# Second stage of a fused attention and two-layer expert kernel: ScalarE puts a copy of the first block product into the bank in which three others accumulate

**Profiler page.** One profiled execution on the slowest core, in us unless ns is written; L12 is line 12 of the kernel. 1 busy time (PEld: TensorE's weight loads), 2 busy tenths in 40 slices (PEclk: granted clock), 3 DMA queues, 4 the chain that ended last, 5 costly groups with the idle time before them and its releaser, 6 DMA issues.

```text
span 2125.6 us, 34922 instructions
## 1 busy us (share of the span) xinstructions
PE 2084.3 (98%) x12100; PEld 1918.4 (90%) x12100; DVE 1469.2 (69%) x2620; ACT 641.0 (30%) x1439; POOL 470.6 (22%) x445
## 2 busy tenths in 40 slices
PE   8889999999999999999999999999999999999999
PEld 8779999999988889999898999989898989888897
DVE  8997544554567875666666666666667888888887
ACT  7752221222232222222222222222223333333332
POOL 6632000000121111111111111111123333333331
PEclk9999999999999999999999999999999999999999
DMA  6400100000000101110110111011013112121121
GB/s 198 130 30 10 50 30 0 30 20 10 0 20 21 40 22 38 39 39 20 39 39 20 39 39 39 20 39 39 21 40 114 64 59 79 59 72 66 59 79 60
DMA packets 69871, 97.62 MB, mean 46 GB/s; under 512 B 4544, under 2 KB 43456, under 8 KB 69824
## 3 DMA queue, kind: packets, MB, share of 16 engines
q1 hardware_dynamic: 69824, 97.03, 13.6%
HBM read 92.29 MB, written 4.72 MB: 46 GB/s over the span
## 4 chain that ended last, share of the span: by engine, by line
PE 91%; DVE 6%; ACT 1%; issue 1%; DMA 0%; DVEq 0%; SPq 0%; ACTq 0%
PE ps L620 19%; PE ps L622 19%; PE ps L621 19%; PE ps L696 11%; PE ps L698 11%; PE ps L697 11%; PE ps L544 1%; PE ps L577 1%; ACT expo L798 1%; DVE act_lo L1190 1%; DVE row_max L1058 1%; DVE w_lo L1258 0%; DVE acc L1311 0%; DVE acc L1356 0%; PE ps L540 0%
## 5 line engine op out<-in xcount | busy, mean ns | idle before, releaser
L1313 DVE SCALAR_TENSOR_TENSOR acc<-ps,prob,acc 128x512 f32<-128x512 f32 x528 | 382.3, 746 | 131.2 <-PE ps L622 131.1
L696 PE MATMUL ps<-x,w_hi 128*128 128x384 f32 x1344 | 453.6, 337 | 5.4 <-DVE u_c L1278 3.5
L620 PE MATMUL ps<-w_hi,h_hi 128*128 128x512 f32 x1152 | 450.2, 391 | 5.3 <-DVE acc L1313 5.3
L698 PE MATMUL ps<-x,w_lo 128*128 128x384 f32 x1344 | 451.3, 336 | 0.0
L622 PE MATMUL ps<-w_hi,h_lo 128*128 128x512 f32 x1152 | 451.0, 392 | 0.0
L621 PE MATMUL ps<-w_lo,h_hi 128*128 128x512 f32 x1152 | 450.9, 391 | 0.0
L697 PE MATMUL ps<-x,w_hi 128*128 128x384 f32 x1344 | 450.4, 335 | 0.0
L457 POOL TENSOR_TENSOR w_sum<-w_raw 128x256 f32<-128x256 f32 x64 | 48.1, 752 | 1044.2 <-DMA w_raw<-w 1044.2
L696 PEld LDWEIGHTS ps<-x,w_hi 128*128 128x128 f32 x1344 | 252.8, 188 | 18.9 <-issue 8.0
L620 PEld LDWEIGHTS ps<-w_hi,h_hi 128*128 128x128 f32 x1152 | 216.9, 188 | 49.5 <-issue 4.5
L622 PEld LDWEIGHTS ps<-w_hi,h_lo 128*128 128x128 f32 x1152 | 216.9, 188 | 45.6
(11 more groups left out here) (130 smaller groups left out, 3028.0 us busy)
## 6 DMA issues: line engine op xcount, KB each, us to landing
w_raw<-w SPq DMA_DIRECT2D x128, 512.0 KB, 3.8
v_t<-v_win SPq DMA_DIRECT2D x16, 384.0 KB, 4.5
k_t<-kT SPq DMA_DIRECT2D x16, 288.0 KB, 3.0
q_pad<-qT SPq DMA_DIRECT2D x32, 144.0 KB, 3.9
result<-acc SPq DMA_DIRECT2D x5, 768.0 KB, 3.6
w_raw<-w_gate SPq DMA_DIRECT2D x6, 512.0 KB, 3.6
w_raw<-w_val SPq DMA_DIRECT2D x6, 512.0 KB, 4.6
w_raw<-w_out SPq DMA_DIRECT2D x6, 512.0 KB, 5.6
```

Of the source, the lines that this page charges most:

```text
L620: nc.tensor.matmul(dst, wh, xh, start=(m == 0), stop=False)
L696: nc.tensor.matmul(dst, hi, x_hi, start=(opens and c == 0), stop=False, skip_group_check=True)
L698: last = nc.tensor.matmul(dst, lo, x_hi, start=False, stop=(c == HALF_D - 1), skip_group_check=True)
L1313: nc.vector.scalar_tensor_tensor(out=o, in0=y, scalar=weight, in1=o, op0=ALU.mult, op1=ALU.add).then_inc(o_free, 1)
```

**Old kernel.**

- median of 3 runs: 2127.3 us (2126.01 to 2128.45)
- the profiled execution: 2127.39 us, span 2125.6 us
- granted TensorE clock, mean: 0.994 of full
- TensorE busy: 2084.3 us, 98% of the span
- VectorE busy: 1469.2 us, 69%
- ScalarE busy: 641.0 us, 30%
- chain that ended last: TensorE 91%, VectorE 6%, ScalarE 1%

**Task.**

```python
for e in range(E):                     # N, D, E, F = 2304, 512, 8, 1024
    h = np.maximum(x @ w1[e], 0.0)
    ye = h @ w2[e]
    out += P[:, e:e + 1] * ye          # P: routing weights, normalized 8 times over rows and columns
```

**Change tried.** Two of the seven products change places (S1 by T1_ now comes second, S2 by T2_ third), and S2 by T2_ no longer opens its bank but accumulates. ScalarE copies the first product from bank 0 into bank 1 (`seeded`), and the third, fifth and seventh product accumulate there. ScalarE copies the second product (`y_c22`) and the third sum (`u2_c12`) to SBUF; VectorE makes two sums where it made five. The last of the four blocks is read from bank 1 directly. One matmul by the identity into bank 1 comes ahead of the stage, once.

```diff
--- before.py
+++ after.py
@@ -62,9 +62,9 @@
 B11, B21, B22, T4, T1_, T2_, T3 = range(OPS)
 X_ORDER = (T1_, T2_, B21, B22, T3, T4, B11)
 
-PRODUCTS = ((A11, B11, 0, True), (S2, T2_, 1, True), (S1, T1_, 2, True), (A12, B21, 0, False),
+PRODUCTS = ((A11, B11, 0, True), (S1, T1_, 2, True), (S2, T2_, 1, False), (A12, B21, 0, False),
             (S3, T3, 1, False), (S4, B22, 2, False), (A22, T4, 1, False))
-P1, P6, P5, C11, U3, C12, C21 = range(1, OPS + 1)
+P1, P5, U2, C11, U3, C12, C21 = range(1, OPS + 1)
 OUT_BANK, ROUTE_BANK = 3, 7
 FPE = F2 // FU
 FPS = E * FPE
@@ -144,7 +144,6 @@
         w1_lo = [at(f"w1_lo{s}", o, [P, OPS, HALF_D, P], F32R) for s, o in enumerate((146176, 130048))]
         w2_hi = [at(f"w2_hi{s}", o, [P, FC, D], F32R) for s, o in enumerate((153344, 163584))]
         w2_lo = [at(f"w2_lo{s}", o, [P, FC, D], F32R) for s, o in enumerate((157440, 167680))]
-        p1_c21 = at("p1_c21", 137216, [P, TS])
         u2_c12 = at("u2_c12", 161536, [P, TS])
         y_c22 = at("y_c22", 171776, [P, TS])
         logit_t = at("logit_t", 122880, [P, N])
@@ -209,8 +208,11 @@
         w2_hi_ready = sem("w2_hi_ready")
         w2_ready = sem("w2_ready")
         prod_ready = sem("prod_ready")
-        p1_copied = sem("p1_copied")
-        sum_ready = sem("sum_ready")
+        seeded = sem("seeded")
+        p5_copied = sem("p5_copied")
+        u2_copied = sem("u2_copied")
+        c22_ready = sem("c22_ready")
+        c12_ready = sem("c12_ready")
         h_hi_ready = sem("h_hi_ready")
         h_ready = sem("h_ready")
         o_ready = sem("o_ready")
@@ -680,16 +682,16 @@
                     if not (isinstance(k, int) and k == 0):
                         if (a, b) == (A11, B11):
                             pe.wait_ge(h_ready, 4 * k - 3)
-                        elif (a, b) == (S2, T2_):
-                            pe.wait_ge(sum_ready, 5 * k)
-                    if (a, b) == (A12, B21):
-                        pe.wait_ge(p1_copied, k + 1)
+                        elif (a, b) == (S1, T1_):
+                            pe.wait_ge(c12_ready, k)
+                    if (a, b) == (S2, T2_):
+                        pe.wait_ge(seeded, k + 1)
                     elif (a, b) == (S3, T3):
-                        pe.wait_ge(sum_ready, 5 * k + 1)
+                        pe.wait_ge(u2_copied, k + 1)
                     elif (a, b) == (S4, B22):
-                        pe.wait_ge(sum_ready, 5 * k + 2)
+                        pe.wait_ge(p5_copied, k + 1)
                     elif (a, b) == (A22, T4):
-                        pe.wait_ge(sum_ready, 5 * k + 3)
+                        pe.wait_ge(c22_ready, k + 1)
                     for c in range(HALF_D):
                         hi, lo = w1_hi[slot][:, a, c, :], w1_lo[slot][:, a, c, :]
                         x_hi, x_lo = x2[:, pair_slot, b, 0, c, :], x2[:, pair_slot, b, 1, c, :]
@@ -738,6 +740,7 @@
                                  start=True, stop=True).then_inc(cols_summed, 1)
 
             pe.wait_ge(gv_free, GV_FREE0 + 2 * NT1 * U1)
+            nc.tensor.matmul(ps[:, 1, 0:TS], ident[:], acc[:, 0:TS], start=True, stop=True)
             pe.wait_ge(x2_ready, OPS)
             up2(0, 0, 0, 0)
             pe.wait_ge(route_w_ready, 4)
@@ -943,17 +946,21 @@
                 act.wait_ge(prod_ready, OPS * k + P1)
                 if not (isinstance(k, int) and k == 0):
                     act.wait_ge(h_ready, 4 * k)
-                nc.scalar.activation(p1_c21[:], ps[:, 0, 0:TS], ACT.Copy).then_inc(p1_copied, 1)
+                nc.scalar.activation(ps[:, 1, 0:TS], ps[:, 0, 0:TS], ACT.Copy).then_inc(seeded, 1)
+                act.wait_ge(prod_ready, OPS * k + P5)
+                nc.scalar.activation(y_c22[:], ps[:, 2, 0:TS], ACT.Copy).then_inc(p5_copied, 1)
+                act.wait_ge(prod_ready, OPS * k + U2)
+                nc.scalar.activation(u2_c12[:], ps[:, 1, 0:TS], ACT.Copy).then_inc(u2_copied, 1)
                 act.wait_ge(prod_ready, OPS * k + C11)
                 if not (isinstance(k, int) and k < 2):
                     act.wait_ge(o_ready, OUTS * k - OUTS)
                 upper_h(k, par, 0, 0, ps[:, 0, 0:TS])
-                act.wait_ge(sum_ready, 5 * k + 3)
+                act.wait_ge(c22_ready, k + 1)
                 upper_h(k, par, 1, 1, y_c22[:])
-                act.wait_ge(sum_ready, 5 * k + 4)
+                act.wait_ge(c12_ready, k + 1)
                 upper_h(k, par, 1, 0, u2_c12[:])
-                act.wait_ge(sum_ready, 5 * k + 5)
-                upper_h(k, par, 0, 1, p1_c21[:])
+                act.wait_ge(prod_ready, OPS * k + C21)
+                upper_h(k, par, 0, 1, ps[:, 1, 0:TS])
 
             act.wait_ge(y_ready, Y_READY0 + DC * NT1 * (U1 - 1))
             split_w1_unit(0, 0)
@@ -1274,25 +1281,16 @@
 
             def work2(k, par):
 
-                def add(dst, bank, other):
-                    nc.vector.tensor_tensor(dst[:], ps[:, bank, 0:TS], other[:], ALU.add).then_inc(sum_ready, 1)
-
-                dve.wait_ge(p1_copied, k + 1)
-                dve.wait_ge(prod_ready, OPS * k + P6)
-                add(u2_c12, 1, p1_c21)
-                dve.wait_ge(prod_ready, OPS * k + P5)
-                add(y_c22, 2, p1_c21)
+                dve.wait_ge(p5_copied, k + 1)
                 dve.wait_ge(prod_ready, OPS * k + U3)
-                dve.wait_ge(sum_ready, 5 * k + 2)
-                add(y_c22, 1, y_c22)
+                nc.vector.tensor_tensor(y_c22[:], ps[:, 1, 0:TS], y_c22[:], ALU.add).then_inc(c22_ready, 1)
                 lower_h(k, par, 0, 0, ps[:, 0, 0:TS], 1)
+                dve.wait_ge(u2_copied, k + 1)
                 dve.wait_ge(prod_ready, OPS * k + C12)
-                add(u2_c12, 2, u2_c12)
+                nc.vector.tensor_tensor(u2_c12[:], ps[:, 2, 0:TS], u2_c12[:], ALU.add).then_inc(c12_ready, 1)
                 lower_h(k, par, 1, 1, y_c22[:], 2)
-                dve.wait_ge(prod_ready, OPS * k + C21)
-                add(p1_c21, 1, p1_c21)
                 lower_h(k, par, 1, 0, u2_c12[:], 3)
-                lower_h(k, par, 0, 1, p1_c21[:], 4)
+                lower_h(k, par, 0, 1, ps[:, 1, 0:TS], 4)
 
             COPY, ADD, WEIGH = range(3)
             SOON, LATER = range(2), range(2, OUTS)
```

**Effect.** New time over old: 0.9958, so close to no change.

The median is 2119.12 us (2116.47 to 2120.06, 5 runs) against 2127.3 us (2126.01 to 2128.45): a ratio of 0.9958, 95% interval 0.9943 to 0.9972, faster by 8.2 us. The forecast was 2122.0 us in a range of 2118.0 to 2127.5.

What follows compares the result with a forecast made beforehand. It took TensorE to bound the second stage; 3.5 us from waits on u_c and about 1 to 2 us from the accumulation made about 5 us gained, with no new waits: 2122.0 us, range 2118.0 to 2127.5.

Steps and rivals of the forecast that it cites:

- the products keep their order of banks: In the second stage: the change keeps the number of products and the sequence of banks they use; no size given.
- The three waits on u_c go: Second stage: TensorE's waits in three places on VectorE's product sums disappear, saving 3.5 us.
- VectorE must be back some 3 us later: Second stage: VectorE is needed for the fifth product, not the second, three products or 3 us later.
- The waits on the accumulation: TensorE's 5.3 us of waits on output accumulation, in three places, shrink by about 1 to 2 us through VectorE's earlier freedom.
- matmuls at their own pace: Second stage: apart from TensorE's waits of 3.5 and 5.3 us, matmuls alone set the time.
- New waits: none: Third and fifth products: ScalarE's 0.49 us copies fit within the 1.04 us product between, so no wait is added.
- The rival: Copies or hand-overs run 0.1 us past the product between, 96 units: 10 us plus lost gain, about 2133 us; slower 0.11.
- The added matmul: One matmul, run once, set against the same 0.57 us saved at the first unit.

**Why the time came out so.**

**Outcome.** The change made the kernel 8.2 us faster (ratio 0.9958, interval 0.9943 to 0.9972). The main cause is that TensorE no longer waits for VectorE at two places: in the profiled executions 4.8 us come from the routing stretch (650 to 767 us) and 3.5 us from the third pair (1660 to 2097 us). VectorE's copy put back ahead of the fifth product alone took back 3.7 of the 4.8 us, VectorE's copy put back ahead of the last ReLU alone 1.6 of the 3.5 us. With both back the kernel took 2126.72 us, the time of the kernel before (ratio 0.9999, interval 0.9990 to 1.0008). But that equality is in part chance: 1.9 us of the third pair and 0.9 us from 767 to 1590 us stayed gained, and in the profiled execution a start that was 2.9 us slower hid them.

**The forecast of 2122.0 us, a gain of about 5 us.** The measured 2119.12 us lies in its range (2118.0 to 2127.5), in part by luck. It named the waits in the routing stretch and sized them well. It left out 3.5 us in the third pair and 0.9 us of bookkeeping, and of the 1 to 2 us that it gave to the accumulation 0.5 us came. Its premise that the products keep their order of banks does not hold either: the second product now goes to bank 2 and the third to bank 1.

**"The three waits on u_c go, 3.5 us."** (u_c is VectorE's first sum, which the fifth product needed.) Right, and somewhat larger. VectorE came late from the routing sums and TensorE's fifth product waited 0.80, 1.12 and 1.54 us. Matmuls overlap, so the trace's idle times are about 0.3 us short of the true loss each: the units with these waits became 1.1, 1.4 and, with 0.5 us of another wait, 2.3 us shorter. With VectorE's copy put back ahead of the fifth product alone, waits of 0.80, 1.05 and 1.07 us returned and 3.7 of the 4.8 us went.

**The reason given: VectorE must be back some 3 us later, for the fifth product and not for the second.** Half of the reason only. With three operations added that nothing waits for, the stretch kept 1.4 of 4.8 us: the seventh product then waited up to 1.25 us for a sum that VectorE came to late. So both the later need and the lighter load are wanted here; in the third pair the load is irrelevant (3.4 of 3.5 us kept).

**The waits on the accumulation: 1 to 2 us to be saved.** They shrank from 5.3 to 4.2 us, 1.1 us, of which 0.5 us is part of the 4.8 us of the routing stretch. The other 0.6 us, of the longest wait at the change of pair, was given back: TensorE then waited 3.8 us for the next pair's `x` where it had waited 1.7 us. Its clock fell to half after that wait (0.57 granted from 1614 to 1618 us); in the kernel before it had fallen after the 2.8 us wait on the accumulation (0.50 granted from 1608 to 1614 us). The waits of the stretch are 1.5 us longer together, less of it ran at half clock (0.98 granted against 0.95), and it came out 0.3 us longer.

**The term that was missing: 3.5 us in the third pair.** The forecast took this stretch for matmuls at their own pace, because TensorE's waits show nothing there. In fact the first weight load of every unit waited for VectorE's last low part of `w1`. The trace puts that down as idle time of the weight loads by "issue", 6.9 us in 23 places from 1700 to 2066 us, 0.18 and 0.39 us by turns (0.65 us once), where about 0.1 us is left in the changed kernel. By the starts of the units, a unit there took a mean of 15.63 us before and 15.50 us after. The chain is: last ReLU, ScalarE's high parts of `w1` and `w2`, GpSimd's low part of `w2`, and VectorE's low parts of `w1`, which take longer beside GpSimd's. One unit of the kernel before:

```profile
1808.66 0.53 ACT L939 ACTIVATE h_hi<-p_c 128x384 fp32r<-128x384 f32 x1 [0.52 <-DVE p_c L1278]
...
1811.50 3.22 DVE L1258 TENSOR_TENSOR w_lo<-w_raw,w_hi 128x512 fp32r<-128x512 f32 x2
...
1811.99 2.45 POOL L471 TENSOR_TENSOR w_lo<-w_raw,w_hi 128x1024 fp32r<-128x1024 f32 x1 [5.16 <-ACT w_hi L924]
```

and of the changed kernel:

```profile
1801.93 0.49 ACT L942 ACTIVATE h_hi<-ps 128x384 fp32r<-128x384 f32 x1
...
1805.22 2.40 POOL L473 TENSOR_TENSOR w_lo<-w_raw,w_hi 128x1024 fp32r<-128x1024 f32 x1 [4.61 <-ACT w_hi L927]
...
1805.36 3.13 DVE L1265 TENSOR_TENSOR w_lo<-w_raw,w_hi 128x512 fp32r<-128x512 f32 x2
```

Since the last ReLU reads the bank directly, GpSimd starts 3.5 us and not 4.1 us after the start of the unit's `down2` (mean of 22 units), and VectorE's last low part ends 0.2 us sooner (7.90 against 8.09 us), just in time. Only 0.2 of the 0.6 us arrive because the order turns: before, VectorE's first part started ahead of GpSimd and only the second waited behind it (means of 681 and 2621 ns, 1720 to 2060 us); after, GpSimd is ahead and both of VectorE's parts end behind it (2742 and 412 ns). The two VectorE operations of this line take 1.02 us together in the routing stretch, beside no GpSimd work (at 663.88 us) and 3.1 to 3.2 us here. The Trainium skill, SBUF — State Buffer, section "Who interferes with whom", says that a VectorE instruction with two SBUF inputs contends with a GpSimd instruction that reads SBUF, for a port pair that is an exclusive lock; the trace agrees with those numbers. Putting a copy on VectorE ahead of the last ReLU gave back 1.6 us of the 3.5.

**The rest.** 0.5 of the other 1.9 us, and the 0.9 us from 767 to 1590 us, come from bookkeeping: the kernel before counts five sums in one semaphore and waits for 5k+n, the changed one counts units in separate semaphores. The kernel before with nothing but that edit gained 1.0 us from 767 to 1590 us and 0.5 us in the third pair. The last 1.4 us stayed in every kernel with the new order of products, whatever VectorE did. In the three kernels with VectorE's copy back ahead of the last ReLU GpSimd starts as late as before, but takes 2.50 and not 2.56 us, and VectorE's last low part ends 0.05 us sooner (8.04 us), which in 28 units would be the 1.4 us, an estimate. Whether the order or the accumulation does it stays open.

**"New waits: none."** Right but for 0.2 us. The copy from bank to bank takes 0.475 us within a product of 1.04 us, and one weight load, at the change of pair, waits 0.2 us for it in the changed kernel; the waits of the trace list no other on it. The rival, copies that run past the product between them in every unit, did not occur: from 767 to 1590 us the changed kernel is within 0.1 us of the kernel before with separate semaphores alone.

**The added matmul, set against 0.57 us saved at the first unit.** Right in size: the first product's first matmul starts 0.48 us after the matmul before the stage where it had been 0.13 us, and its second matmul follows after 0.47 us and not 0.18, together 0.64 us. No saving at the first unit can be told from a start that varies by nearly 3 us. The Trainium skill, PSUM — Partial Sum Buffer, section "The four PSUM rules", says that ScalarE's writes do not touch the bits that decide between overwriting and adding, and that these are set by an earlier matmul; that would be this matmul's part. No run here left it out.

**What to carry to other kernels.**

When an engine comes late at a few places, look for both: what waits for it first after its return, and how much it does before that; easing one of them alone returned 1.1 and 1.4 of 4.8 us here. A stretch in which TensorE shows no waits can still lose a tenth of a microsecond per unit: compare the start of the same step over many units, and look at the idle time of the weight loads, also where it is called "issue". Judge an experiment of a few microseconds by stretches of the trace, since three of the totals here came out as expected with parts that did not.

**What the hardware showed that was not expected.**

- ScalarE's copy of 128x384 from bank to bank takes 475 ns, to SBUF 492 ns.
- Semaphore bookkeeping can cost time where TensorE seems fed: with 468 instructions less in all queues the stretch of 823 us from 767 us on ran 1.0 us shorter, with the same matmuls in the same order.
- The second of VectorE's two low parts of 128x256 of `w1` takes a mean of 412 ns when GpSimd is out of the way and 2621 ns when GpSimd's operation comes ahead of it (both from 1720 to 2060 us, after and before).
